# Weights split row by row on GpSimd, sums of u on VectorE, eight banks for two stages

**Profiler page.** The page is one execution under the profiler, slowest core; times in us unless marked ns, Lnnn a source line. Parts: engine busy times, 40 slices in busy tenths (PEclk is TensorE's granted clock), DMA queues, the critical chain, the costliest instruction groups (busy, mean ns, idle before and its releaser), DMA issues.

```text
span 735.4 us, 15786 instructions
## 1 busy us (share of the span) xinstructions
PE 698.2 (95%) x6600; PEld 651.0 (89%) x6600; DVE 476.2 (65%) x661; ACT 321.4 (44%) x474; POOL 207.6 (28%) x218
## 2 busy tenths in 40 slices
PE   4897999999999999999979998999989999899998
PEld 3776988888899889999977998989989899898998
DVE  3689456764547345483497669675896758967575
ACT  3477267876646456443534404134041340413400
POOL 1999101101010101047647261120601206022010
PEclk9999999999999999999989999999989999999999
DMA  9993256454514742459757595832947329482082
GB/s 338 317 315 141 86 181 218 140 176 135 192 37 144 227 137 73 152 183 401 273 192 312 215 363 185 266 123 78 317 160 260 122 80 312 159 284 100 3 304 86
DMA packets 55645, 143.17 MB, mean 195 GB/s; under 512 B 4896, under 2 KB 36384, under 8 KB 50976
## 3 DMA queue, kind: packets, MB, share of 16 engines
q1 hardware_dynamic: 44784, 85.15, 33.7%
q0 software_dynamic: 10800, 57.15, 22.1%
HBM read 109.38 MB, written 32.90 MB: 193 GB/s over the span
## 4 chain that ended last, share of the span: by engine, by line
PE 79%; DVE 7%; issue 5%; ACT 4%; DMA 3%; POOL 1%; DVEq 0%; ACTq 0%
PE ps L947 14%; PE ps L949 14%; PE ps L948 14%; PE ps L836 8%; PE ps L838 8%; PE ps L837 8%; PE ps L824 3%; PE ps L826 3%; PE ps L825 3%; DMA w_stage<-in_tok 2%; PE ps L798 2%; PE ps L774 2%; DMA a_qk<-in_qk 1%; DVE hu L1495 1%; PE ps L809 1%
## 5 line engine op out<-in xcount | busy, mean ns | idle before, releaser
L836 PE MATMUL ps<-tok_h,z_h 128*128 128x384 f32 x384 | 132.6, 345 | 4.2 <-DVE z_l L1175 3.8
L838 PE MATMUL ps<-tok_h,z_l 128*128 128x384 f32 x384 | 129.0, 336 | 0.0
L837 PE MATMUL ps<-tok_l,z_h 128*128 128x384 f32 x384 | 128.6, 335 | 0.0
L647 POOL TENSOR_TENSOR xT_l<-xT_f,xT_h 128x512 fp32r<-128x512 f32 x17 | 21.9, 1286 | 203.7 <-ACT xT_f L1588 203.7
L836 PEld LDWEIGHTS ps<-tok_h,z_h 128*128 128x128 f32 x384 | 72.1, 188 | 7.8 <-issue 4.6
L837 PEld LDWEIGHTS ps<-tok_l,z_h 128*128 128x128 f32 x384 | 72.2, 188 | 0.5
L838 PEld LDWEIGHTS ps<-tok_h,z_l 128*128 128x128 f32 x384 | 72.1, 188 | 0.0
L949 PE MATMUL ps<-ring_w,v_op_l 128*128 128x384 f32 x168 | 56.1, 334 | 0.0
L947 PE MATMUL ps<-ring_w,v_op_h 128*128 128x384 f32 x168 | 56.1, 334 | 0.0
L948 PE MATMUL ps<-ring_w,v_op_h 128*128 128x384 f32 x168 | 56.1, 334 | 0.0
L1843 ACT ACTIVATE x_op_h<-hu 128x768 fp32r<-128x768 f32 x16 | 13.5, 846 | 95.9 <-DVE hu L1495 95.9
(11 more groups left out here) (160 smaller groups left out, 1777.5 us busy)
## 6 DMA issues: line engine op xcount, KB each, us to landing
ring_w<-sg_dram POOLq DMA_DIRECT2D x28, 1152.0 KB, 6.3
a_qk<-in_qk SPq DMA_DIRECT2D x24, 768.0 KB, 5.1
a_v<-in_v SPq DMA_DIRECT2D x24, 520.0 KB, 5.3
ring_w<-ch_dram POOLq DMA_DIRECT2D x21, 512.0 KB, 5.5
ring_w<-wo_dram POOLq DMA_DIRECT2D x16, 512.0 KB, 4.7
sg_dram<-ring_w SPq DMA_DIRECT2D x21, 384.0 KB, 8.2
u_o<-xT_dram SPq DMA_DIRECT2D x32, 192.0 KB, 3.1
uT_dram<-u_o SPq DMA_DIRECT2D x32, 192.0 KB, 2.5
```

The lines of the kernel that those rows point to most:

```text
L647: nc.gpsimd.tensor_tensor(xT_l[:, :, :], xT_f[:, :, :], hi(xT_h[:, :, :]), ALU.subtract)\
L836: nc.tensor.matmul(o, z_h[:, s, d], tk_h[:, w], start=(s == 0), stop=False)
L837: nc.tensor.matmul(o, z_h[:, s, d], tk_l[:, w], start=False, stop=False)
L838: last = nc.tensor.matmul(o, z_l[:, s, d], tk_h[:, w], start=False, stop=(s == 2 * TILES - 1))
```

**Timings so far.**

| what | value |
|---|---|
| time, median of 3 runs | 739.68 us (739.41 to 740.37) |
| the profiled execution, its own time | 737.18 us |
| its span | 735.4 us |
| TensorE matmul busy | 698.2 us (95%) |
| VectorE busy | 476.2 us (65%) |
| ScalarE busy | 321.4 us (44%) |
| GpSimd busy | 207.6 us (28%) |
| TensorE on the chain that ended last | 79% |

**Reference program.**

```python
# attention: chunks of 32 queries, 64 keys each (8 memory, 16 left, 32 own, 8 right), softmax, 8 heads of 64
theta = x @ w_theta
y = einsum('ts,bsd->btd', w_tok_r, x * cos(theta)) + einsum('ts,bsd->btd', w_tok_i, x * sin(theta))
u = x + y
x2 = u + maximum(u @ w_ch, 0)                     # channel mixing
h = gelu(x2 @ w_in)                               # tanh form, 512 -> 1024
u2, v = h[..., :512], h[..., 512:]
v_n = (v - mean(v)) / sqrt(var(v) + 1e-6) * g_ln
v_s = einsum('ts,bsd->btd', w_sg, v_n) + b_sg[None, :, None]
out = x2 + (u2 * v_s) @ w_out
```

**Change tried.**

1. The three later weights (w_v, w_u, w_out; four rows of 128 x 512 each) are loaded row by row, split on GpSimd after the last twelve tiles' `split_xT` in the token mixing, and stored in DRAM as high and low parts; w_v and w_u are loaded back split, before the first batch. Before, they were loaded whole and split by ScalarE and GpSimd in the first batch.
2. The sums of the next batch's u are made by VectorE ahead of the gate's first addition; before, by GpSimd. The load of the next u waits for fewer low parts of v. The last two low parts of the first u go from GpSimd to VectorE.
3. The sums of the channels' weights are put aside, not over the first u's operands; the first two operands of u are split before them, and the table of the gelu is loaded between.
4. WU and WO use eight banks each, not four, and wait by bank; the first product of each half of WV and WO waits for its operands one by one.

```diff
+    row_f = w_stage[:, 0, :]
+    row_h = at("row_h", [P, WCH], F32R, WS_AT + 4 * WCH)
+    row_l = at("row_l", [P, WCH], F32R, WS_AT)
-    U_BANKS = (4, 5, 6, 7)
-    O_BANKS = (0, 1, 6, 7)
+    U_BANKS = (4, 5, 6, 7, 0, 1, 2, 3)
+    O_BANKS = (0, 1, 6, 7, 2, 3, 4, 5)
+    FIRST_ROW_AT = NT - ROWS
...
@@ sync
-            sp.wait_ge(mix_ready, NR)
-            sp.dma_start(wu_f[:, :, :], w_u).then_inc(wuf_loaded, 16)
-            sp.dma_start(wo_f[:, :, :], w_out).then_inc(wof_loaded, 16)
...
-                    sp.wait_ge(v_low, b * 7 + 7)
+                    sp.wait_ge(v_sum, b * 4 + 4)
+                    sp.wait_ge(v_low, b * 7 + 5)
...
@@ gpsimd
+            def load_row(c):
+                if c:
+                    pool.wait_ge(row_stored, 32 * c)
+                nc.gpsimd.dma_start(row_f, row_from(c)).then_inc(row_loaded, 16)
+            def split_row(c):
+                pool.wait_ge(row_loaded, 16 * c + 16)
+                nc.gpsimd.tensor_scalar(row_h[:, :], row_f, 1.0, None, ALU.mult).then_inc(row_hi, 1)
+                pool.wait_ge(row_hi, c + 1)
+                nc.gpsimd.tensor_tensor(row_l[:, :], row_f, hi(row_h[:, :]), ALU.subtract).then_inc(row_low, 1)
+                pool.wait_ge(row_low, c + 1)
+                nc.gpsimd.dma_start(row_to(c, 0), hi(row_h[:, :])).then_inc(row_stored, 16)
+                nc.gpsimd.dma_start(row_to(c, 1), hi(row_l[:, :])).then_inc(row_stored, 16)
-            for n in range(LAST_X + 1, NT):
+            for n in range(LAST_X + 1, FIRST_ROW_AT):
                 split_xT(n)
+            load_row(0)
+            for c in range(ROWS):
+                split_xT(FIRST_ROW_AT + c)
+                split_row(c)
+                if c + 1 < ROWS:
+                    load_row(c + 1)
...
-            low_rows(wv_h, wv_l, wv_f, wv_hi, wv_low)
...
-            low_rows(wu_h, wu_l, wu_f, wu_hi, wu_low)
+            pool.wait_ge(made_low, MADE)
+            pool.wait_ge(row_stored, 32 * ROWS)
+            nc.gpsimd.dma_start(wv_w[:, :, :, :], wv_dram).then_inc(wv_loaded, 16)
+            pool.wait_ge(mix_ready, NR)
+            nc.gpsimd.dma_start(wu_w[:, :, :, :], wu_dram).then_inc(wu_loaded, 16)
...
-                    if first and i == 2:
-                        low_rows(wo_h, wo_l, wo_f, wo_hi, wo_low)
                 load_sg(b, 4)
                 load_sg(b, 5)
-                if not last:
-                    add_u(b + 1, 0)
                 load_sg(b, 6)
-                if not last:
-                    add_u(b + 1, 1)
...
                 if not last:
-                    add_u(b + 1, 2)
-                    add_u(b + 1, 3)
...
@@ tensor, WO (WV alike, with x2_low)
-                    if r % DC == 0:
-                        pe.wait_ge(gd_low, b * 4 + 2 * (t + 1))
...
-                    if r >= DC:
-                        pe.wait_ge(o_ready, b * REGIONS + r - 3)
...
+                    if r % 2 == 0:
+                        pe.wait_ge(sg_added, b * 7 + (4, 3, 6, 7)[r // 2])
+                    def o_terms():
+                        for j in range(FC):
+                            d = 2 * t + j // 2
+                            if r % DC == 0 and j % 2 == 0:
+                                pe.wait_ge(gd_low, b * 4 + d + 1)
...
@@ vector
+            low_u(0, 0)
+            low_u(0, 1)
             add_weights(3)
             take_u(NR - 3)
-            low_u(0, 0)
-            low_u(0, 1)
             take_u(NR - 2)
             for s in range(4):
-                add_first_u(s)
+                add_u(0, s, first=True)
             take_u(NR - 1)
-            for i in range(2, 5):
+            for i in range(2, 7):
                 low_u(0, i)
...
+                if not last:
+                    for s in range(4):
+                        add_u(b + 1, s)
                 add_up(SG, gate_at, sg_copied, sg_added, 2, 1, C11, C21, None)
...
@@ scalar
-            act.wait_ge(made_low, MADE)
+            act.wait_ge(made_low, CH_MADE)
             high_u(0, 0)
             high_u(0, 1)
-            high_rows(wv_h, wv_f, wv_loaded, wv_hi)
+            nc.scalar.activation(table_of[:, :], half_pi[:, :], ACT.Gelu_apprx_tanh)
+            for j in range(CH_MADE, MADE):
+                make_hi(j)
...
-                if first:
-                    high_rows(wu_h, wu_f, wuf_loaded, wu_hi)
...
-                        high_rows(wo_h, wo_f, wof_loaded, wo_hi)
```

More of the change, by code:

```diff
@@ L136, in build @@
     wq = at("wq", [P, 2, 4, WCH], F32, THETA_AT)
[L137 to L140, removed]
+    ws = at("ws", [P, 4, TH], F32, ZF_AT)
+    ws_aside = at("ws_aside", [P, 2, WCH], F32, BT_AT + 5 * 4 * 3 * TH)
+    wv_w = at("wv_w", [P, 2, DC, HALF], F32R, THETA_AT)
     x2_f = at("x2_f", [P, DC, SEQ], F32, TOK_AT)
@@ L146, in build @@
     WU_AT = X_AT + 8 * QUARTER * 4
[L147 to L153, removed]
+    wu_w = at("wu_w", [P, 2, DC, HALF], F32R, WU_AT)
+    assert WU_AT + 16384 <= Z_AT
     sums = at("sums", [P, 4, QUARTER], F32, Z_AT)
@@ L176, in build, with row_from, row_to @@
     wo_dram = nc.dram_tensor("wo_dram", (FC, P, 2 * DM), F32, kind="Internal").ap()
+    wv_dram = nc.dram_tensor("wv_dram", (P, 2, DC, HALF), F32, kind="Internal").ap()
+    wu_dram = nc.dram_tensor("wu_dram", (P, 2, DC, HALF), F32, kind="Internal").ap()
+    ROWS = DC + DC + FC
+    def row_from(c):
+        unit, k = (w_v, w_u, w_out)[c // DC], c % DC
+        return unit[:, k, :]
+    def row_to(c, part):
+        k = c % DC
+        return wo_dram[k, :, part * DM:(part + 1) * DM] if c >= 2 * DC else (wv_dram, wu_dram)[c // DC][:, part, k, :]
     ORDER = (1, 2, 6, 7, 4, 5, 3)
@@ L269, in build @@
         made_stored = ring("made_stored", 8)
+        row_loaded = sem("row_loaded")
+        row_hi = sem("row_hi")
+        row_low = sem("row_low")
+        row_stored = sem("row_stored")
         wv_loaded = sem("wv_loaded")
[L271 to L279, removed]
+        wu_loaded = sem("wu_loaded")
         qk_loaded = ring("qk_loaded", 2)
@@ L426, in made_from, with sum_of @@
             kind, k = (B_FROM if unit < 3 else A_FROM)[i]
-            return kind, k, (wq[:, (unit + 1) % 2, k, 0:SIZE[unit]] if kind == "q" else ws[:, k, 0:SIZE[unit]])
+            return kind, k, wq[:, (unit + 1) % 2, k, 0:SIZE[unit]] if kind == "q" else sum_of(unit, k)
+        def sum_of(unit, k):
+            if unit < 3:
+                return ws[:, k, :]
+            return w_stage[:, k, :] if k < 2 else ws_aside[:, k - 2, :]
         @block.sync
@@ L565, in _ @@
                             load_unit(3)
-                        if j == 20:
-                            sp.dma_start(wv_f[:, :, :], w_v).then_inc(wv_loaded, 16)
             store_u(NR - 1)
@@ L739, in batch @@
                     power(b, i)
-                    if first and i == 2:
-                        low_rows(wo_h, wo_l, wo_f, wo_hi, wo_low)
                 load_sg(b, 4)
                 load_sg(b, 5)
-                if not last:
-                    add_u(b + 1, 0)
                 load_sg(b, 6)
-                if not last:
-                    add_u(b + 1, 1)
-                if first:
-                    pool.wait_ge(wo_stored, 32)
                 for k in range(FC):
@@ L943, in _, with multiply @@
                         transpose_x(n)
-            def multiply(o, terms):
+            def multiply(o, terms, n):
                 for k, (sh, sl, mh, ml) in enumerate(terms):
@@ L948, in multiply @@
                     nc.tensor.matmul(o, sh, ml, start=False, stop=False)
-                    last = nc.tensor.matmul(o, sl, mh, start=False, stop=(k == len(terms) - 1))
+                    last = nc.tensor.matmul(o, sl, mh, start=False, stop=(k == n - 1))
                 return last
@@ L965, in token_terms, with seven @@
                     yield op[0][:, k, d], op[1][:, k, d], h[:, w], l[:, w]
-            def seven(ready, terms, free):
+            def seven(ready, terms, n, free):
                 for i, p in enumerate(ORDER):
@@ L971, in seven @@
                     for m in range(2):
-                        last = multiply(ps[:, SEVEN_BANKS[i] + m, 0:TH], list(terms(i, m)))
+                        last = multiply(ps[:, SEVEN_BANKS[i] + m, 0:TH], terms(i, m), n)
                     last.then_inc(mm_done, 1)
@@ L988, in ch_free @@
                     elif not first:
[L990 to L993, removed]
+                        pe.wait_ge(o_ready, b * REGIONS - (6, 2, 0, 4)[i])
                     else:
@@ L997, in ch_free, with v_terms @@
                             pe.wait_ge(xT_split, NT)
-                seven(ch_ready, lambda i, m: small_terms(CH_PLACE[i], u_op[i], m), ch_free)
+                seven(ch_ready, lambda i, m: small_terms(CH_PLACE[i], u_op[i], m), 2, ch_free)
                 if first:
-                    pe.wait_ge(wv_low, DC)
+                    pe.wait_ge(wv_loaded, 16)
                 for i in range(TILES):
                     t, q = i // 3, slice((i % 3) * P, (i % 3 + 1) * P)
```

(90 more changed lines are left out.)

**After the run.** Faster: a run takes 3.0% less time than it did.

The kernel after takes 717.91 us (715.43 to 719.12), the kernel before 739.84 us (739.41 to 740.37): ratio 0.9699, 95% interval 0.967 to 0.9728. That is 21.9 us gained.

The account below looks back on a forecast made before the run. TensorE was taken as the limit from the first channel mixing on. Idle 13.9 us plus clock 3.1 and 7.2 us, less some 2 us, gave 22 us: 739.7 to 717.5 us, range 711 to 726.

Parts of the forecast that it names:

- The sums of the next u: Beside the gate: taking these sums off GpSimd ends the waits of about 2.7 us where the output product begins, first three batches.
- Half of the operands: At the output product: starting on half the operands adds slack; no size of its own was given.
- The first batch: Three weights' splits leave the path, u's sums run without GpSimd beside them, the 5.2 us wait goes; clock adds 3.1 us.
- The 5.2 us wait: First batch: TensorE's single idle wait with no releaser named; claimed to go entirely, 5.2 us gained.
- Idle time: TensorE after 300 us: 8.7 us of waits for low halves and 5.2 us without releaser all go, 13.9 us.
- The clock: Stretches at lower clock behind each wait recover: 28 x 0.11 = 3.1 us and 3 x 60 x 0.04 = 7.2 us.
- The row splits: Token mixing: 24 row operations fall where TensorE has work throughout and GpSimd idles; charged 1 to 2 us.
- The rival that VectorE would wait for u's transfer ahead of the gate: Ahead of every gate: about 743 us; chance of slower 0.03, shared with row splits holding up VectorE's tile work.

**Why the prediction was right.**

The main cause of the gain is that GpSimd's subtractions no longer hold up VectorE's gate, on which the output product waits: with these sums alone moved to VectorE the kernel before went from 738.93 to 728.53 us, 10.4 us less. In the profiles of the whole change the stages from the first batch's gate to the end are 14.4 us shorter, in that of the sums alone 12.5 us. The second cause lies in the first batch ahead of its gate, 8.4 us shorter, mostly because the weights' splits have left it.

**The sums of the next u: held.** The forecast put the three waits of 2.7 us at the output product down to GpSimd's subtractions, which stretched two gate operations of VectorE from 1.15 to 4.94 us. With only these sums moved to VectorE all three waits were gone. Conversely, two subtractions of GpSimd that nobody uses, put back at that place in the kernel after, stretched the pair to 4.19 us and cost 4.4 us; with four banks and whole waits as well, they cost 10.5 us. That is contention, not a dependence. The Trainium skill says it in "SBUF — State Buffer", section "SBUF: two separate sides": VectorE and GpSimd share one pair of ports, and whichever operation comes first holds it. The trace agrees that they exclude each other (4.94 us against 1.15 us); it does not bear out that the first one wins, since in the kernel before the gate operation starts at 437.25 us, GpSimd's first at 437.58 us, and it was the gate that waited.

**Half of the operands: held, as slack.** The forecast said that starting the output product on half of its operands adds slack. With GpSimd out of the way this slack buys nothing: undone with the eight banks, the kernel takes 718.51 us against 717.91 us. Where the gate is late, it and the eight banks are worth 6.7 us (729.06 against 722.33 us); the two were not run apart.

**The first batch: the gain held, half of the reason did not.** The forecast said that the splits of three weights leave the path, and that the sums of u run without GpSimd beside them. The part from the channel mixing to the first matmul of the gate fell from 56.0 to 47.6 us, by 8.4 us; the forecast's terms for it, 5.2 us and 0.5 us of waits and 3.1 us of clock, make 8.8 us. With the order ahead of the first batch put back and the splits still gone it is 49.8 us; with the new order and the splits still in it, 53.3 us. So some 6 us go with the splits, and 2 to 3 us with the order, which the forecast had no term for. That the sums run free of GpSimd is wrong: they took 1.40, 1.86, 2.04 and 0.94 us, because GpSimd still splits the channels' weights beside the first three. What helped is that they started at 360.55 us, and not at 365.11 us. The 5.2 us wait has two causes: the order alone left 0.2 us of it but made a wait of 3.3 us at the next product, since GpSimd's split of w_v then lay beside the low halves of u, and the splits gone without the order left 1.7 us; only both together end it. The last two low halves of u moved from GpSimd to VectorE wherever the splits moved, so their share in the 6 us is not shown, and the splits' move alone, on the kernel before, was not run.

**Idle time: exact.** All 13.9 us of waits from 300 us on are gone; the view of the waits has no line left there.

**The clock: 9.0 us for 10.3 us.** From the first matmul of the channel mixing to the end the span fell from 370.9 to 348.0 us, by 22.9 us; less the 13.9 us of waits, 9.0 us are left. The forecast's 10.3 us came from mean clocks of two windows, one of which stood for three batches, and counted some of the loss twice: the lower clock (0.50, 1.2 GHz) began while TensorE still sat idle, for 2.7 us in the first wait and 0.8 and 0.6 us in two of the others, 4.0 us in all, and half of that, 2.0 us, lies in the waits already. Of the other direction, 0.7 us, no run shows the source. Windows of the kernel before (length, busy PE, PEld, DVE, ACT, POOL; granted clock; DMA share; GB/s), the end of the first wait and the matmuls behind it:

```profile
371.31:373.98 2.67, 0.00 (x0) 0.03 (x1) 2.67 (x4) 1.57 (x3) 0.42 (x1) 0.50 0.03 12
373.98:378.12 4.14, 4.14 (x13) 4.14 (x14) 3.97 (x4) 1.67 (x3) 2.42 (x2) 0.50 0.46 153
```

Nor was each wait followed by the lower clock, as the forecast had it: after the one of 0.5 us it stayed at 1.00.

**The row splits: nothing, for a charge of 2 us.** TensorE's work in the stretch where the rows are split is the same before and after. The same columns, for the kernel before:

```profile
130.00:210.00 80.00, 79.52 (x1205) 70.86 (x1204) 47.58 (x76) 57.27 (x78) 9.01 (x7) 1.00 0.48 156
210.00:300.00 90.00, 89.43 (x1206) 81.35 (x1205) 44.87 (x74) 50.61 (x72) 7.73 (x6) 1.00 0.39 119
```

And after:

```profile
130.00:210.00 80.00, 79.53 (x1206) 71.07 (x1205) 49.84 (x75) 58.31 (x80) 27.75 (x29) 1.00 0.61 198
210.00:300.00 90.00, 89.43 (x1203) 81.13 (x1202) 44.98 (x74) 49.85 (x70) 40.27 (x41) 1.00 0.54 177
```

GpSimd is busy 68 us there instead of 17 us, VectorE only 2.4 us longer, and TensorE no less. The 1.1 us that the first part lost lies ahead of the first row, which is split at 157 us: from 30 to 90 us the granted clock was 0.94, and 1.00 in the profile before. Two kernels without the row splits (the sums alone and the order alone) have 0.94 there too, so it isn't the splits.

**The rival that VectorE would wait for u's transfer ahead of the gate** came true and cost nothing: it waited 11.7 us in three batches, in pauses of its own, and no wait of TensorE followed.

That the sum meets the time so closely is partly luck: 13.9 + 9.0 - 1.1 = 21.8 us of span, against 13.9 + 10.3 - 2 = 22 us forecast. A clock term 1.3 us too large made up for a charge that wasn't due, and the 1.1 us has nothing to do with the charge.

**What to carry to other kernels.**

When an operation on VectorE takes four times what the same operation takes elsewhere in the same trace, look at what GpSimd does in that stretch before looking for a dependence; the cure is to move either engine's work to a stretch where the other one pauses, even if that makes VectorE's list longer. Preparation that is needed once belongs where an engine idles beside a TensorE with work to do, not in the first pass that uses it. A consumer that starts on the operands that are there is cheap insurance: it shows nothing while all is well, and took 6.7 us, with the eight banks, off the cost of a late chain here.

**What the runs showed of the hardware.**

Which operation is stretched depends on where it reads from. The timelines of the kernel before, first batch, VectorE and then GpSimd:

```profile
431.00 2.18 DVE L1318 TENSOR_TENSOR x_op_l<-hu,x_op_h 128x768 fp32r<-128x768 f32 x1
433.13 0.96 DVE L1378 TENSOR_TENSOR g_quarter<-ps,t_hi 128x768 f32<-128x768 f32 x1
```

```profile
430.52 1.83 POOL L703 TENSOR_TENSOR sums<-u_f 128x768 f32<-128x768 f32 x1 [2.82 <-DMA u_f<-uT_dram]
...
432.89 2.00 POOL L703 TENSOR_TENSOR sums<-u_f,sums 128x768 f32<-128x768 f32 x1
...
439.39 1.85 POOL L703 TENSOR_TENSOR sums<-u_f,sums 128x768 f32<-128x768 f32 x1
```

And from its chain of waits (start us, us, what), the two gate operations:

```profile
437.25 0.04 DVE g_quarter L1489
437.28 4.30 issue
441.58 0.62 DVE g_quarter L1489
```

The subtraction with both inputs in SBUF took 2.18 us beside GpSimd (0.96 us alone); the addition with one input in PSUM took its 0.96 us while GpSimd worked from 432.89 to 434.89 us. The first of the two gate operations, 0.62 us when alone, held VectorE from 437.25 us until the second came on at 441.58 us, after the last of two GpSimd operations, of 1.86 and 1.85 us, had ended at 441.24 us. It didn't run at half speed beside them, which would have taken 1.2 us: it stood still. "SBUF — State Buffer" of the Trainium skill (section "SBUF: two separate sides") names both: an operation of VectorE with two inputs in SBUF (or in a mode that uses both ports) meets a GpSimd operation that reads SBUF, and the loser blocks for the whole of the other's instruction. The trace agrees, with 2.18 against 0.96 us and with the 4.30 us of standing.

The clock after a wait isn't a matter of its length alone. In the kernel before, each wait of 2.73 us was followed by slow matmuls (mean clock over the 10 us from its end 0.83, 0.70 and 0.86, between the levels 1.00 and 0.50). With the order alone changed, waits of 2.74 us were followed by 1.00, 0.83 and 1.00; with waits of 1.99 us, by 0.83, 0.83 and 1.00; waits of 0.9 us or less in the run with idle GpSimd work were followed by 1.00 each time. In the kernel before, the three output products behind such a wait took 18.3, 19.5 and 18.0 us, against 16.6 to 16.8 us in the kernel after. So the price of such a wait in these runs lay between its own length and 2.8 us more.
